# Second MoE: one-tile units for every expert after the first, and SyncE waits for the last scatters

### What does this kernel compute?

```python
attn_out = _attn_ref(**attn_kwargs)                 # 4 x 8 heads x 768 x 64, local + global keys
x = np.ascontiguousarray(attn_out.transpose(0, 2, 1, 3)).reshape(B * S, H * D)
x = _moe_ref(x=x, **moe_kwargs)                     # soft MoE, 8 experts x 4 slots
return _moe2_ref(x=x, **moe2_kwargs)

def _moe2_ref(x, w_gate, w1, w2):                   # N, D, E, F = 3072, 512, 8, 1024
    logits = x @ w_gate
    expert_idx = np.argmax(logits, axis=1)
    ...                                             # probs: softmax of the logits
    gate_w = probs[np.arange(N), expert_idx]
    for e in range(E):
        mask = expert_idx == e
        if not mask.any():
            continue
        xe = x[mask]
        h = np.maximum(xe @ w1[e], 0.0)
        ye = h @ w2[e]
        out[mask] = gate_w[mask, None] * ye
```

### What was edited?

The first expert (rank 0) keeps units of two tiles. Every other expert's units hold one tile: 24 products, then the hidden products of the unit after it, still for 256 tokens. The plan's word gets wider fields, the bound on units grows from 21 to 34 and that on tiles shrinks from 42 to 36, and a second row of `tr` gives the first column of each unit. In such a unit ScalarE rectifies the next unit's four quarters before it copies the weights ahead. The wait for the last scatters moves from GpSimd to SyncE.

```diff
--- before.py
+++ after.py
@@ -45,8 +45,8 @@
 SLOTS = NE * SPE
 REP = P // SLOTS
 EPS = 1e-9
-MAXU = TT // 2 + NE + 1
-MAXT = 2 * MAXU
+MAXU = TT + NE + 2
+MAXT = TT + NE + 4
 WSIZE = DC * F
 MEMW = 4
 EXT = 8 - MEMW
@@ -1263,7 +1263,7 @@
 
 
     rt = sb(st, "rt", [1, 3, NE], I32)
-    tr = sb(st, "tr", [1, MAXU], I32)
+    tr = sb(st, "tr", [1, 2, MAXU], I32)
     Gst = sb(st, "Gst", [P, F], F32R)
     spare = mem[:, 1, :]
     Ysb = spare[:, 0:D]
@@ -1295,8 +1295,12 @@
     place = sb(st, "place", [1, NE])
     nt_i = sb(st, "nt_i", [P, 2, 2, NE], I32)
     nt = sb(st, "nt", [P, 2, NE])
-    upto = sb(st, "upto", [P, 2, NE])
-    begin = sb(st, "begin", [P, 2, NE])
+    upto = sb(st, "upto", [P, 3, NE])
+    begin = sb(st, "begin", [P, 3, NE])
+    lead = sb(st, "lead", [P, NE])
+    pairs = sb(st, "pairs", [P, NE])
+    spans = sb(st, "spans", [P, NE])
+    twice = sb(st, "twice", [1, 1])
     base = sb(st, "base", [P, NE])
     pos = sb(st, "pos", [P, TT])
     pos_i = sb(st, "pos_i", [P, TT], I32)
@@ -1311,7 +1315,7 @@
     pick = sb(st, "pick", [1, 2, NE, NE])
     picked = sb(st, "picked", [1, 2, NE])
     past = sb(st, "past", [1, MAXU, NE])
-    tr_f = sb(st, "tr_f", [1, MAXU])
+    tr_f = sb(st, "tr_f", [1, 2, MAXU])
 
     F1 = sb(st, "F1", [P, TT, 2])
 
@@ -1408,11 +1412,11 @@
 
     def plan(eng, r):
 
-        word = eng.value_load(rt[0:1, 1, bass.ds(rank_at(r), 1)], min_val=0, max_val=(1 << 19) - 1)
-        return ((word & 15).with_bounds(min_val=1, max_val=TT // 2),
-                ((word >> 4) & 31).with_bounds(min_val=0, max_val=MAXU - 3),
-                ((word >> 9) & 31).with_bounds(min_val=1, max_val=TT),
-                (word >> 14).with_bounds(min_val=0, max_val=TT + NE - 2))
+        word = eng.value_load(rt[0:1, 1, bass.ds(rank_at(r), 1)], min_val=0, max_val=(1 << 22) - 1)
+        return ((word & 31).with_bounds(min_val=1, max_val=TT),
+                ((word >> 5) & 63).with_bounds(min_val=0, max_val=MAXU - 3),
+                ((word >> 11) & 31).with_bounds(min_val=1, max_val=TT),
+                (word >> 16).with_bounds(min_val=0, max_val=TT + NE - 2))
 
     def count(eng):
 
@@ -1479,6 +1483,11 @@
                 sp.sem_inc(sp_passed, 1)
                 load_v2(sp, e, raw, v2_loaded[1])
 
+        sp.wait_ge(rt_ready, 1)
+        total = all_tiles(sp)
+        sp.wait_ge(stored, total * 16)
+        sp.sem_inc(sp_passed, 1)
+
     @block.gpsimd
     def _(pool):
         pool.sem_inc(y_quarter, 4)
@@ -1496,7 +1505,7 @@
                 index = src_i[:, 2 * u:2 * u + 2] if u else src_0[:]
             else:
                 index = src1[:]
-                nc.gpsimd.tensor_copy(src1[:], src_i[:, bass.ds(column(u * 2), 2)]).then_inc(src_copied, 1)
+                nc.gpsimd.tensor_copy(src1[:], src_i[:, bass.ds(first_column(u), 2)]).then_inc(src_copied, 1)
                 pool.wait_ge(src_copied, u - 1)
             if not isinstance(u, int) or u >= 1:
                 pool.wait_ge(cg_turned, turned)
@@ -1506,6 +1515,10 @@
                                              in_offset=bass.IndirectOffsetOnAxis(ap=index[:, i:i + 1], axis=0)
                                              ).then_inc(gathered, 16)
 
+        def first_column(u):
+
+            return pool.value_load(tr[0:1, 1, bass.ds(unit(u), 1)], min_val=0, max_val=MAXT - 2)
+
         gather(0, 0)
         pool.wait_ge(v2_half, 16)
         nc.gpsimd.tensor_copy(w2h[:, 0, chunk(0)], w2l[:, 0, chunk(0)].bitcast(F32)).then_inc(w2_first, 1)
@@ -1513,7 +1526,7 @@
         gather(1, 1)
         pool.wait_ge(rt_ready, 1)
         pool.wait_ge(dst_ready, 1)
-        used, total, last = count(pool), all_tiles(pool), all_units(pool)
+        used, last = count(pool), all_units(pool)
         with pool.Fori(0, used) as rank:
             units, first, tiles, tile0 = plan(pool, rank)
             with pool.Fori(0, units) as j:
@@ -1522,12 +1535,14 @@
                 with pool.If(u + 1 < last):
                     gather(u + 2, u + 2)
 
-                with pool.Fori(0, 1 + (tiles > j * 2 + 1)) as i:
-                    done = tile0 + j * 2 + i
+                at = first_column(u)
+                pair = (rank < 1) * 1
+                with pool.Fori(0, 1 + pair * (tiles > j * 2 + 1)) as i:
+                    done = tile0 + j + pair * j + i
 
                     pool.wait_ge(row_free, u * 2 + i + 1)
                     pool.sem_inc(pool_step, 1)
-                    nc.gpsimd.tensor_copy(dst1[:], dst_i[:, bass.ds(column(u * 2 + i), 1)]).then_inc(dst_copied, 1)
+                    nc.gpsimd.tensor_copy(dst1[:], dst_i[:, bass.ds(column(at + i), 1)]).then_inc(dst_copied, 1)
                     pool.wait_ge(dst_copied, done + 1)
                     pool.wait_ge(y_scaled, u * 2 + i + 3)
                     pool.sem_inc(pool_step, 1)
@@ -1535,9 +1550,6 @@
                         out=out_d, out_offset=bass.IndirectOffsetOnAxis(ap=dst1[:, 0:1], axis=0),
                         in_=Ysb, in_offset=None, bounds_check=TOK - 1, oob_is_err=False
                     ).then_inc(stored, 16)
-
-        pool.wait_ge(stored, total * 16)
-        pool.sem_inc(pool_step, 1)
 
         pool.wait_ge(gathered, (last + 1) * 32)
         pool.sem_inc(pool_step, 1)
@@ -1631,7 +1643,7 @@
                 pe.matmul(Gp[:, 2 + half, :], Rsel[:].rearrange("p r s -> p (r s)"),
                           Gpart[:, half, :], start=True, stop=True).then_inc(g_done, 1)
 
-        def tile(u, i, rank, high, low, between=None):
+        def tile(u, i, rank, high, low, between=None, alone=False):
 
             pe.wait_ge(y_scaled, u * 2 + (i + 1))
             for fc in range(FC):
@@ -1648,9 +1660,9 @@
                 mm = pe.matmul(Yq[i][:], rest, high[:, cols], start=False, stop=(fc == FC - 1))
                 if i == 0 and fc == 1 and not isinstance(u, int):
                     turn(u + 1)
-                if i == 1 and fc % 2:
+                if (i == 1 or alone) and fc % 2:
                     mm.then_inc(y_quarter, 1)
-            if i == 0:
+            if i == 0 and not alone:
                 mm.then_inc(y_first, 1)
 
         def halves_of(rank):
@@ -1703,7 +1715,8 @@
             with pe.Fori(1, used) as rank:
                 units, first = plan(pe, rank)[0:2]
                 with pe.Fori(0, units) as j:
-                    unit_products(first + j, rank, *halves_of(rank))
+                    tile(first + j, 0, rank, *halves_of(rank), alone=True)
+                    hidden(first + j + 1)
 
 
     @block.tensor
@@ -1759,7 +1772,7 @@
 
         def expert(u):
 
-            return act.value_load(tr[0:1, bass.ds(unit(u), 1)], min_val=0, max_val=NE - 1)
+            return act.value_load(tr[0:1, 0, bass.ds(unit(u), 1)], min_val=0, max_val=NE - 1)
 
         def fetch(e):
 
@@ -1792,7 +1805,7 @@
                 fold(r)
         turned_out(1)
         act.wait_ge(rt_ready, 1)
-        e1, e2 = [act.value_load(tr[0:1, i:i + 1], min_val=0, max_val=NE - 1) for i in (1, 2)]
+        e1, e2 = [act.value_load(tr[0:1, 0, i:i + 1], min_val=0, max_val=NE - 1) for i in (1, 2)]
         act.wait_ge(g_low, used * 2 + (used < 2) * 2)
         act.sem_inc(act_passed, 1)
         act.wait_ge(g_kept, 1)
@@ -1802,15 +1815,19 @@
 
         fetch(e2)
 
-        def next_unit(u, ahead):
+        def next_unit(u, ahead, alone=False):
 
             turned_out(u + 1)
+            if alone:
+                for q in range(4):
+                    relu(u + 1, q)
 
             act.wait_ge(hid_done, u * 4 + 8)
             act.sem_inc(act_passed, 1)
             fetch(ahead)
-            for q in range(4):
-                relu(u + 1, q)
+            if not alone:
+                for q in range(4):
+                    relu(u + 1, q)
 
         def rank_done(rank, last):
 
@@ -1827,14 +1844,18 @@
         act.wait_ge(v1_loaded[1], 16)
         for ch in range(W2CH):
             high_in_place(1, ch)
-        with act.Fori(0, used) as rank:
-            units, first = plan(act, rank)[0:2]
-
-            with act.If(units > (rank < 1) * 1):
-                with act.Fori((rank < 1) * 1, units) as j:
+        units = plan(act, 0)[0]
+        with act.If(units > 1):
+            with act.Fori(1, units) as u:
+                next_unit(u, expert(u + 2))
+        rank_done(0, units)
+        with act.If(used > 1):
+            with act.Fori(1, used) as rank:
+                units, first = plan(act, rank)[0:2]
+                with act.Fori(0, units) as j:
                     u = first + j
-                    next_unit(u, expert(u + 2))
-            rank_done(rank, first + units)
+                    next_unit(u, expert(u + 2), alone=True)
+                rank_done(rank, first + units)
 
     def route_dve(dve):
         v = nc.vector
@@ -1893,19 +1914,21 @@
         v.tensor_scalar(nt_i[:, 1, 1, :], nt_i[:, 0, 1, :], 7, None, ALU.logical_shift_right)
         step(v.tensor_tensor_scan(order[:], keep[:, 0, 1:1 + NE], act[:], 0.0, ALU.mult, ALU.add))
```

(63 more changed lines are left out.)

### What did one profiled run look like?

How to read it: one execution, slowest core, us unless ns; L and a number is a source line. 1 busy time by engine, 2 the same in 40 slices (tenths; PEclk the granted TensorE clock), 3 DMA queues, 4 the chain that set the end, 5 groups by cost and what they waited for, 6 DMA issues and landing times.

```text
span 434.7 us, 9356 instructions
## 1 busy us (share of the span) xinstructions
PE 420.7 (97%) x3024; PEld 352.3 (81%) x3025; DVE 236.9 (55%) x789; ACT 210.1 (48%) x416; POOL 207.5 (48%) x213
## 2 busy tenths in 40 slices
PE   8999999999999999998987999999999999999997
PEld 7899999999999998643324967688888888888886
DVE  6667777776776776556200779474333223333333
ACT  3888778778888864322010015273333333322333
POOL 5899999999999920001001020144333444434331
PEclk9999999999999999999999998999999999999999
DMA  7856989889977279469995478511111111111120
GB/s 235 289 219 258 401 344 397 343 361 343 369 241 258 90 261 386 178 234 372 384 387 201 123 297 304 193 62 60 60 36 60 60 60 60 36 60 53 56 54 12
DMA packets 29111, 89.09 MB, mean 205 GB/s; under 512 B 3408, under 2 KB 5968, under 8 KB 29072
## 3 DMA queue, kind: packets, MB, share of 16 engines
q1 hardware_dynamic: 25456, 78.47, 48.6%
q0 software_dynamic: 3296, 9.70, 7.0%
q10 hardware_dynamic: 320, 0.42, 0.4%
HBM read 80.72 MB, written 8.13 MB: 204 GB/s over the span
## 4 chain that ended last, share of the span: by engine, by line
PE 77%; DMA 8%; POOL 7%; DVE 3%; issue 2%; ACT 2%; SPq 0%; DVEq 0%; POOLq 0%; ACTq 0%
PE O L466 12%; PE Yq L1646 11%; PE Yq L1647 11%; PE Yq L1648 11%; PE PT L448 6%; DMA ext<-in_moe_w 5%; POOL kl L401 4%; PE S L439 3%; PE S L438 3%; PE Gp L1577 3%; POOL qs L397 3%; PE XTp L914 3%; PE Lp L1003 2%; DMA k_raw<-in_k 2%; DMA mem<-in_moe_w 2%
## 5 line engine op out<-in xcount | busy, mean ns | idle before, releaser
L543 ACT ACTIVATE shared<-shared,nm 128x256 f32<-128x256 f32 (+1 forms) x192 | 83.6, 483 | 29.9 <-DVE nm L656 29.7
L466 PE MATMUL O<-V,PTs 128*128 128x65 f32 x704 | 90.1, 269 | 0.3 <-ACT PTs L579 0.3
L466 PEld LDWEIGHTS O<-V,PTs 128*128 128x128 f32 x704 | 86.5, 191 | 1.5 <-issue 1.0
L656 DVE CUSTOM_DVE_ANT_0 shared<-S,TA 128x256 f32<-128x256 f32 (+1 forms) x192 | 68.8, 396 | 34.4 <-PE S L439 32.3
L1646 PE MATMUL Yq<-w2h,hh 128*128 x208 | 83.8, 403 | 0.4 <-issue 0.4
L1647 PE MATMUL Yq<-w2l,hh 128*128 x208 | 81.9, 394 | 0.0
L1648 PE MATMUL Yq<-w2h,hl 128*128 x208 | 81.7, 393 | 0.0
L401 POOL TENSOR_TENSOR kl<-k_raw,kh 128x816 fp32r<-128x816 f32 x30 | 57.9, 1930 | 4.8 <-ACT kh L558 2.9
L1948 DVE SCALAR_TENSOR_TENSOR hl<-Gp,hh 128x512 fp32r<-128x512 f32 x56 | 38.1, 688 | 39.9 <-ACT hh L1758 39.8
L397 POOL TENSOR_TENSOR qs<-q_raw,qs 64x768 fp32r<-64x768 f32 x30 | 54.8, 1826 | 2.4
L448 PE MATMUL PT<-ident,shared 128*128 128x128 f32 x352 | 54.7, 274 | 0.0
(11 more groups left out here) (246 smaller groups left out, 561.6 us busy)
## 6 DMA issues: line engine op xcount, KB each, us to landing
mem<-in_moe_w SPq DMA_DIRECT2D x9, 2048.0 KB, 11.0
ext<-in_moe_w SPq DMA_DIRECT2D x6, 2048.0 KB, 15.3
V<-in_v SPq DMA_DIRECT2D x16, 715.0 KB, 6.5
k_raw<-in_k SPq DMA_DIRECT2D x13, 816.0 KB, 6.8
q_raw<-in_q SPq DMA_DIRECT2D x13, 768.0 KB, 4.5
xmem<-in_moe_w SPq DMA_DIRECT2D x2, 2048.0 KB, 8.4
w2h<-in_moe_w SPq DMA_DIRECT2D x1, 2048.0 KB, 10.6
w2l<-in_moe_w SPq DMA_DIRECT2D x1, 2048.0 KB, 15.9
```

Of the source, the lines that this page charges most:

```text
L466: mm = pe.matmul(O[grp % 2][:, at:at + VC], PTs[:, par, (h * kbs + kb) * P:(h * kbs + kb + 1) * P], V[buf][:, h, vb, :], start=(n == 0), s ...
L543: nc.scalar.activation(Pb[:, par, h, 0:width(g)], Pb[:, par, h, 0:width(g)], ACT.Exp, bias=nm[:, par, h:h + 1], scale=-1.0).then_inc(exp_d ...
L656: v.tensor_tensor_reduce(Pb[:, par, h, 0:w], S[par][h][:, 0:w], tab, -SCALE, HUGE, ALU.add, ALU.min, nm[:, par, h:h + 1]).then_inc(biased, 1)
```

### How long did it take before?

| what | before |
|---|---|
| time, median of 3 runs | 436.54 us (436.4 to 437.35) |
| profiled execution: its own time / its span | 436.52 / 434.7 us |
| granted TensorE clock, mean | 0.996 of full speed |
| TensorE matmul busy | 420.7 us (97%), 3024 instructions |
| VectorE / ScalarE / GpSimd busy | 236.9 / 210.1 / 207.5 us |
| chain that ended last | PE 77%, DMA 8%, POOL 7%, DVE 3%, issue 2%, ACT 2% |
| products of `tile`, L1646 to L1648 | 3 x 208, mean 403, 394 and 393 ns |
| scalings L2021 / scatters L1534 / gathers L1505 | 26 / 25 / 26 |

### What happened to the run time?

About level: a run takes 0.26% less time than it did.

| what | before | after |
|---|---|---|
| time, median (lowest to highest) of 19 runs each | 437.14 us (436.11 to 438.27) | 436.12 us (434.82 to 436.85) |
| ratio, with 95% interval | | 0.9974 (0.9963 to 0.9984) |
| profiled execution: its time / its span | 436.52 / 434.7 us | 436.15 / 434.4 us |
| products of the second MoE | 3 x 208 | 3 x 200 |

What follows compares the result with a forecast made beforehand. The prediction took TensorE to bound the second MoE to the end of its last unit, with a padding tile there; 436.54 - 3.3 (end of span) + 0.2 (routing) = 433.4 us, range 432.3 to 434.6.

Steps and rivals of the forecast that it cites:

- The padding tile was taken to bound the end: Second MoE's last unit: TensorE bound to the end; without its padding tile it ends at 426.5 instead of 432.0 us.
- the tail of 1.1 us: End of kernel: last row 433.6, span 434.7 us before; same tail behind the landing gives 431.4, 3.3 us less.
- the wait's move was priced at nothing: Wait for the last scatters: SyncE waiting in GpSimd's place costs or gains nothing, as GpSimd has no work left.
- 4.5 to the landing: Last real tile: scaled at 425.83, scatter issued at 427.47, both unmoved, landing 2.8 us after issue, at 430.3.
- The routing's price: Routing, ahead of the line publishing the experts: three more small operations, some 0.1 us each, 0.2 us more as estimate.
- The reading of the data: Second MoE: first expert has 24 tiles in 12 units, the second one tile in one unit, its second tile padding.
- TensorE was free 5.5 us earlier: End of second MoE: TensorE ends with the eight products for the unit after, 426.5 instead of 432.0 us.
- The copies for the unit that never comes: After the last unit: rectification and copies run back to back, ending near 429.5 us, ahead of the scatter's landing.

### Why was the prediction wrong?

**What was measured.** The time fell by a ratio of 0.9974, 1.1 us, where 433.4 us and a gain of 3.1 us against the 436.54 us of the runs then at hand had been forecast. The direction was right, the size was not.

**The main cause.** What set the end, before and after, was GpSimd's closing DRAIN, a sequencer's instruction of 4.5 to 4.8 us, behind which the final barrier of all engines stood. Before, GpSimd waited for the last scatter to land (429.7 us) and its drain ran from 430.0 to 434.5, 0.9 us past VectorE, the next engine to be ready. After, it ran from 429.4 to 434.2, 2.6 us past SyncE, the next one there. With the wait handed to SyncE and nothing else changed the kernel was 0.9 us faster (ratio 0.9979, 0.9968 to 0.9991). With the one-tile unit and the new routing and the wait left on GpSimd it was not faster (1.0014, 1.0002 to 1.0027). So the measured gain comes from the moved wait. The dropped padding tile, taken alone, gains nothing, because it, and what VectorE does behind it, ended 0.9 us ahead of the drain.

**The step that failed: who ends last.** The prediction read the end from the lists of busy rows. The last one stood 1.1 us ahead of the span's end, and that was called a tail that would follow whatever came last. It was no tail of VectorE: VectorE was through 0.9 us before GpSimd's drain was, and the barrier behind the last drain took only 0.2 us. From this one misreading came two wrong prices. The padding tile was taken to bound the end, and the tail of 1.1 us was put behind the landing of the scatter, where 5.0 us lay before and 3.0 after. And the wait's move was priced at nothing, "GpSimd has no work left", while a drain of 4.5 us still lay behind that wait. Moving the wait let the drain overlap the scatter's flight; counted from the start of the last real tile's scaling (425.83 us before, 427.04 after) it started at 2.4 us instead of 4.2, and took 0.3 us longer. On this count the span's end came at 7.4 us instead of 8.9. The forecast had it at 5.6 (431.4 against 425.83): 4.5 to the landing and 1.1 of tail, where 4.4 and 3.0 were measured. So the 1.1 is the term of the sum that failed.

**How the two halves meet.** With the wait moved alone, the padding tile does become the last to end: the end stood 8.0 us behind the last real scaling, and 7.4 us once the padding tile was gone too. So of the 1.5 us that the end gained, 0.9 belong to the wait and 0.6 to the tile, and the 0.6 are to be had only after the 0.9. The routing's price comes off. The 0.6 rest on single traces: the ratios of the wait alone (0.9979) and of the whole change (0.9974) lie too near each other to tell them apart.

**What held.** The reading of the data was right: products of tiles fell from 3 x 208 to 3 x 200, one tile, and in the kernel after 24 tiles were scaled on the line for units of two and one on the line for units of one. Against the last real scaling TensorE was free 5.5 us earlier. In the kernel after the scatter landed 4.4 us behind its scaling (forecast 4.5), 2.8 us behind its issue. Before, it had taken 2.2 us from the issue, which the median of 2.8 over all scatters had hidden. The copies for the unit that never comes ended ahead of the landing, as forecast, 3.1 us behind the scaling (forecast 3.7). The routing's price was nearly right, though three operations at 0.1 us each, as the prediction priced them, make 0.3 and not 0.2: from the row that picks each token's expert to the one that publishes the experts it was 3.86 us before (243.91 to 247.77) and 4.10 after (245.86 to 249.96), 0.24 us more, and 4.11 in the kernel after with the wait put back on GpSimd. The sum as it should have been: 1.5 us of the tail less 0.24 of the routing, 1.3 us or a ratio of 0.997.

**The other engines' drains.** In the traces of both kernels and of the three variants SyncE's closing DRAIN took 13 ns, VectorE's 99 to 241, TensorE's 62 to 296, ScalarE's 132 or, where it began while the last copy still ran, 1448 to 1450; GpSimd's took 4410 to 4822. The Trainium skill, page "VectorE: DVE Perf Modes", section "The DRAIN you can't avoid", describes the DRAINs of preamble and postamble as about 12 ns, constant, on all five engines. The ones here stand on the line where the kernel's own block closes, so it is not shown that they are of that kind; SyncE's is near that figure, the other engines' are not, and the measurement decides.

**What stays open.** What GpSimd does in those 4.5 us was not taken apart, and whether it is owed to the indirect DMAs that it issued was not tried. The drain was 0.3 us longer where the scatter's own row on GpSimd was still running at its start (4.77 and 4.82 us) than behind the landing (4.49 twice) or with none issued for 2 us (4.41). Counted from the end of that row (429.66 and 427.93 us) the two long ones last 4.50 us as well, so the extra time is as long as the rest of the row, and the flight of the scatter added nothing that these traces show.

### What carries over to other kernels?

Before pricing what lies at the end of a kernel, look up the closing DRAIN and the barrier of every engine, not only the last busy row: in all five kernels here the end came 0.2 us behind the last drain. In a kernel that closes like this one GpSimd is the engine to let go first; the wait for its own last DMAs belongs on an idle engine, and the last write, where it can be a plain one, too. A padding tile on the busiest engine is worth only what that engine's end is later than the next one's, which was less than nothing here until the wait had moved.

### What did the runs show of the hardware?

- GpSimd's closing DRAIN: 4492, 4773, 4822, 4492 and 4410 ns in five traces, against 13 ns on SyncE and 99 to 241 ns on VectorE. The 4773 and 4822 began while the row of GpSimd's last scatter ran, and ended 4.50 us after it. With one-tile units, the kernel ended 8.9 us behind the last scaling with GpSimd's last wait kept, 7.4 with it moved to SyncE, and 3.9 with GpSimd's last scatter replaced by a plain write of SyncE.
- A plain 256 KB write to the output issued by SyncE landed 2.1 us after its issue, the scatters of GpSimd after 2.2 to 2.8. In the kernel after, GpSimd's last scatter began 0.9 us after the scaled tile was ready (427.79 to 428.67 us); SyncE's write, in the kernel that has it, 0.03 us after (428.68 to 428.71).
